# Token 384's row: four products in four column tiles of 32, copied out in four pieces

### What is the reference?

```python
k_n = k / (np.linalg.norm(k, axis=-1, keepdims=True) + 1e-06)
state = np.zeros((B, H, D, D), dtype=np.float32)
for t in range(S):
    kt, vt, bt = (k_n[:, :, t], v[:, :, t], beta[:, :, t, None])
    y[:, :, t] = np.einsum('bhd,bhde->bhe', q[:, :, t], state)
    v_old = np.einsum('bhde,bhd->bhe', state, kt)
    state = state + bt[:, :, :, None] * np.einsum('bhd,bhe->bhde', kt, vt - v_old)
...
x = attn_out.transpose(0, 2, 1, 3).reshape(B, S, H * D)
u = x + (x.transpose(0, 2, 1) @ U @ V).transpose(0, 2, 1)
x = u + np.maximum(u @ w_ch1, 0.0) @ w_ch2
X = np.fft.fft(np.fft.fft(x, axis=1), axis=2)
u = x + np.real(X)
un = (u - mean(u)) / np.sqrt(var(u) + 1e-06)
out = u + np.maximum(un @ w_ch1, 0.0) @ w_ch2
```

### What was edited?

Each group's four products go to partitions 0, 32, 64 and 96 of the bank, all to its columns 0 to 127 (96 of them used), where before they went to partition 0 at columns 0, 128, 256 and 384. Each has so a column tile of 32 of its own. The row is then on four partitions, and ScalarE copies it with four copies of 96 elements in place of one of 384; the semaphore counts up with the last of them.

```diff
@@ ScalarE: middle(c, g)
                 act.wait_ge(s_blank, 1)
                 act.wait_ge(s_mid[g], c % 2 + 1)
-                nc.scalar.copy(x_part_of(x_sb, NC - 1, 2 * (c % 2) + g)[0:1],
-                               pb[g][0:1].rearrange("p (h d) -> p h d", h=H)[:, :, 0:D]).then_inc(s_mid_out[g], 1)
+                for p in range(HP):
+                    last = nc.scalar.copy(
+                        x_part_of(x_sb, NC - 1, 2 * (c % 2) + g)[0:1, 2 * p:2 * p + 2],
+                        pb[g][32 * p:32 * p + 1, 0:C].rearrange("p (o d) -> p o d", d=DP)[:, :, 0:D])
+                last.then_inc(s_mid_out[g], 1)
@@ TensorE: middle(c, k, g)
                 for p in range(HP):
                     last = nc.tensor.matmul(
-                        pb[g][0:1, C * p:C * p + C].rearrange("p (o d) -> p o d", d=DP)[:, :, 0:D],
+                        pb[g][32 * p:32 * p + 1, 0:C].rearrange("p (o d) -> p o d", d=DP)[:, :, 0:D],
                         q_row[:, 2 * (c % 2) + g, p:p + 1], state[c % 2][:, g, p], start=True, stop=True)
                 last.then_inc(s_mid[g], 1)
```

### Where does the old version spend its time?

How to read it: one execution, slowest core, us unless ns; L and a number is a source line. 1 busy time by engine, 2 the same in 40 slices (tenths; PEclk the granted TensorE clock), 3 DMA queues, 4 the chain that set the end, 5 groups by cost and what they waited for, 6 DMA issues and landing times.

```text
span 1003.7 us, 25943 instructions
## 1 busy us (share of the span) xinstructions
PE 978.4 (97%) x11226; PEld 936.6 (93%) x11226; DVE 562.6 (56%) x1127; ACT 408.3 (41%) x798; POOL 161.9 (16%) x184
## 2 busy tenths in 40 slices
PE   4899999999999999999999999999999999999998
PEld 3688899888988999999999999999999999999998
DVE  7889889888887543223224353854445353444222
ACT  4788777877876432222122221332122112212111
POOL 5755555543431200000000000000000000000000
PEclk9999999999999999999999999999999999999999
DMA  6222222222121320000000100220100000010011
GB/s 140 56 55 56 56 56 56 56 56 56 41 54 34 111 64 1 1 1 1 1 1 1 56 1 1 96 64 1 42 30 2 22 27 24 1 41 25 8 34 38
DMA packets 80736, 36.68 MB, mean 37 GB/s; under 512 B 53304, under 2 KB 79856, under 8 KB 80624
## 3 DMA queue, kind: packets, MB, share of 16 engines
q1 hardware_dynamic: 80624, 35.02, 13.0%
HBM read 30.29 MB, written 7.13 MB: 37 GB/s over the span
## 4 chain that ended last, share of the span: by engine, by line
PE 95%; DVE 2%; issue 1%; ACT 1%; POOL 1%; DMA 0%; SPq 0%; DVEq 0%; POOLq 0%
PE xb L2056 12%; PE zb L2010 10%; PE zb L2012 10%; PE zb L2011 10%; PE xb L2167 6%; PE pb L2056 6%; PE xb L2060 6%; PE pb L2287 5%; PE zb L2147 3%; PE pb L2060 3%; PE cb L2211 3%; PE cb L2227 2%; PE cb L2200 2%; PE cb L2223 2%; PE cb L2184 1%; PE pb L2270 1%
## 5 line engine op out<-in xcount | busy, mean ns | idle before, releaser
L921 DVE SCALAR_TENSOR_TENSOR hid_l<-zb,hid_h 128x384 fp32r<-128x384 f32 x192 | 106.8, 556 | 340.2 <-ACT hid_h L1538 340.0
L1538 ACT ACTIVATE hid_h<-zb 128x384 fp32r<-128x384 f32 x192 | 94.3, 491 | 454.7 <-PE zb L2012 448.7
L2010 PE MATMUL zb<-act_h,w1h 128*128 128x384 f32 x576 | 193.0, 335 | 0.0
L2012 PE MATMUL zb<-act_h,w1l 128*128 128x384 f32 x576 | 192.7, 334 | 0.0
L2011 PE MATMUL zb<-act_l,w1h 128*128 128x384 f32 x576 | 192.5, 334 | 0.0
L2056 PE MATMUL xb<-w2h,hid_h 128*128 128x384 f32 x352 | 122.8, 349 | 0.0
L2056 PE MATMUL xb<-w2l,hid_h 128*128 128x384 f32 x352 | 118.1, 335 | 0.0
L1058 DVE CAST_PREDICATED zi<-merge_mask,zb 128x512 f16<-128x512 uint8 x144 | 99.9, 699 | 17.3 <-PE zb L2147 15.9
L2010 PEld LDWEIGHTS zb<-act_h,w1h 128*128 128x128 f32 x576 | 108.1, 188 | 0.5
L2011 PEld LDWEIGHTS zb<-act_l,w1h 128*128 128x128 f32 x576 | 108.1, 188 | 0.0
L2012 PEld LDWEIGHTS zb<-act_h,w1l 128*128 128x128 f32 x576 | 108.1, 188 | 0.0
(11 more groups left out here) (224 smaller groups left out, 1788.8 us busy)
## 6 DMA issues: line engine op xcount, KB each, us to landing
stage<-moe_w_ch SPq DMA_DIRECT2D x24, 384.0 KB, 3.1
kq_t<-q_t SPq DMA_DIRECT2D x24, 256.0 KB, 3.2
k_raw<-k SPq DMA_DIRECT2D x24, 192.0 KB, 3.0
v_in<-v SPq DMA_DIRECT2D x24, 192.0 KB, 2.7
y_mem<-x_sb SPq DMA_DIRECT2D x12, 192.0 KB, 6.6
out<-x_sb SPq DMA_DIRECT2D x12, 192.0 KB
out<-y_mem SPq DMA_DIRECT2D x8, 192.0 KB
stage<-c_dft_s SPq DMA_DIRECT2D x3, 385.0 KB, 3.1
```

Source lines behind the costliest of these rows:

```text
L921: nc.vector.scalar_tensor_tensor(hid_l[:, f % 2], up_b[f % 2][:, 0:HALF], 0.0, hid_h[:, f % 2], ALU.max, ALU.subtract).then_inc(m_hl, 1)
L1538: nc.scalar.activation(hid_h[:, f % 2], up_b[f % 2][:, 0:HALF], ACT.Relu).then_inc(m_hh, 1)
L2010: nc.tensor.matmul(bank, ah, bh, start=start, stop=False)
L2012: return nc.tensor.matmul(bank, al, bh, start=False, stop=stop)
```

### How fast was the old version?

| | before |
|---|---|
| time, median of 3 runs | 1006.0 us (1005.67 to 1006.18) |
| profiled execution, its own time | 1005.53 us |
| its span in the profile | 1003.7 us |
| PE busy | 978.4 us (97%) |
| DVE busy | 562.6 us (56%) |
| ACT busy | 408.3 us (41%) |
| PE's share of the chain that ended last | 95% |
| PE `middle` products, line 2241 | 32 records, starts from 192.9 to 220.0 us |
| ACT `middle` copies, line 1629 | 4, starts from 194.1 to 220.4 us |
| PE `middle` in the chain that ended last | 1.41 us from 193.01, 1.50 us from 218.77 |

### What was predicted before the run?

TensorE was taken to bound the kernel, ScalarE close behind; some 0.15 us lost in the first stretch and 0.3 us gained in the second sum to about 0.2 us faster, 1005.8 us, 8 times in 10 between 1004.8 and 1006.7 us.

### Did it help?

About level: a run takes 0.17% more time than it did.

The changed kernel takes 1007.62 us (median of 20 runs, 1007.14 to 1009.27) against 1006.0 us (20 runs, 1005.47 to 1006.72): the ratio is 1.0017, 95% interval 1.001 to 1.0023. It is slower by about 1.6 us.

A forecast was written before the change was run, and what follows sets the result against it.

The forecast's parts named there:

- A 96-wide copy should then cost about 0.145 us: ScalarE's row copies: four cost 0.58 us, 0.21 us more per group than one 384-wide copy, 0.42 us per stretch.
- strongest way to a slower end: Both stretches: small copies cost 0.25 us each, TensorE is held up about 1 us in each, 1008.1 us; slower by over 0.2%: 0.06.
- TensorE's freed 0.95 us: Products in four column tiles free some 0.95 us of TensorE per stretch, 1.9 us (0.19%) in all, at most.
- become a wait, and some 0.15 us are lost: First stretch: TensorE waits for the eviction behind the copies, ending about 195.9 but wanted by 195.73; some 0.15 us lost.
- ScalarE gains about 0.1 us: Second stretch: ScalarE's 0.48 us of waits for the products vanish, 0.42 us of longer copies come in.
- 0.3 us for TensorE: Second stretch: TensorE's own gain is mostly held back by the evictions that follow; 0.3 us is allowed for it.
- my estimate is about 0.5 us: TensorE's sixteen product records: 1.48 us on one column tile, 0.88 us alternating between two, about 0.5 us on four.

### Why was the prediction wrong?

The forecast was 1005.8 us, no change, between 1004.8 and 1006.7 us; the kernel took 1007.62 us against 1006.0 us.

**The main cause of the loss.** The four products of a group leave their row on partitions 0, 32, 64 and 96, and ScalarE's copies of them run one strictly after the other: a copy of 96 elements takes 0.23 us and the next begins 0.24 us after it. The row is made in two stretches, near 193 and near 220 us of the span. Eight such copies took 1.94 us in each, where two copies of 384 had taken 0.84 us in the first, and two things hang on them in TensorE's order: the key transposes, which want the bank, and the solver step that wants the eviction behind the copies. With the products put back in partition 0 and the row still copied in four pieces, the copies stepped by 0.13 us and the kernel took 1006.23 us. With the products put back and the copies alone reading the four partitions, they stepped by 0.24 us and it took 1007.63 us, the whole loss. With the products in tiles and all four copies reading partition 32, they stepped by 0.13 us again and it took 1006.09 us.

**The step that failed: "A 96-wide copy should then cost about 0.145 us", four per group in place of one 384-wide copy, 0.42 us more per stretch.** It was worked out from copies and evictions that all start at partition 0 and overlap the next by about 0.1 us. For pieces that start at one partition it was nearly right (0.13 us). It was carried over to pieces that each start at another partition, where the overlap is gone: 0.24 us each, 1.10 us more in the first stretch, and 0.11 us again since the eviction behind them no longer overlaps the last copy (1.96 us after the copies' start in place of 0.75 us). The prediction's strongest way to a slower end, 0.25 us per copy and 1008.1 us, had the price right; the range ended at 1006.7 us and left it out.

**First stretch: TensorE's freed 0.95 us "become a wait, and some 0.15 us are lost".** That the gain turns into a wait was right; the size and a part of the reason were not. ScalarE began its copies as late as before relative to the rest, so faster products could not help them, and TensorE waited for the bank (0.45 us) and for the eviction (0.73 us). With that eviction 1.21 us further behind the copies' start the stretch lost 0.96 us. But ScalarE is not the only engine close behind TensorE, as the prediction took it to be: with the tiles kept and one 384-wide copy per group (1005.75 us) the stretch neither lost nor gained, since TensorE then waited for a step of VectorE, `zi` (0.60 us), and its own step behind VectorE's next one, `x`, began 0.06 us after that was done, as it had before the change. Copies at no extra cost would not have brought the 0.95 us through.

**Second stretch: "ScalarE gains about 0.1 us", and 0.3 us for TensorE.** The prediction counted on two waits of ScalarE for the products, 0.20 and 0.28 us, to vanish. With the tiles and the single copy the stretch gained 0.42 us, but one wait of 0.17 us stayed, because the second group's products themselves waited 0.41 us for another step of VectorE, `x_t`. With the tiles and four copies from one partition, 0.13 us apart, it gained 0.06 us. That is near the prediction's own price, with about 0.1 us more at either end of the copies where the partition changes, so the 0.3 us was probably too much even at that price. With the pieces from four partitions it lost 0.64 us.

**The products, "my estimate is about 0.5 us" for the sixteen records of a stretch.** Right in the first: 0.51 us in place of 1.48 us. In the second the wait for `x_t` falls between the two groups, and they took 1.10 us in place of 1.57 us.

The Trainium skill, page "ScalarE: Activation LUTs", section "What ACT_TABLE_LOAD costs", says that back-to-back ACTIVATE instructions overlap by about 93 ns. The copies in these traces agree where consecutive copies start at the same partition (0.22 us long, 0.13 us apart) and not where the partition changes (0.23 us long, 0.24 us apart).

What stays open is why a change of the start partition stops the overlap; the runs show only when it does.

### What carries over to other kernels?

When a product is spread over column tiles, count what the eviction then costs: a result that lay on one partition comes back on four, and each piece is an instruction of its own. Here the tiles took about 1 us off TensorE's products in the first stretch and the copies cost ScalarE 1.1 us more there, on the path that TensorE waits for. Before a small instruction's cost is scaled down from wider ones, check whether the small ones will follow each other as the wide ones did: here those all started at one partition, and the pieces did not. And look for every engine that stands just behind the one that gets faster: here VectorE would have held the gain of the first stretch even without the pieces.

### What did the runs show of the hardware that was not expected?

In these runs a copy from PSUM on ScalarE overlaps the end of the copy ahead only if both start at the same partition of the source. Within one run, copies of 48 elements began 0.09 us after a copy from the same partition and 0.19 us after a copy from another; copies of 96 elements, in different runs, stepped by 0.13 and 0.24 us. With 192 elements from alternating partitions the step was 0.32 us, and a copy took 0.31 us. The same holds for an eviction of another PSUM bank that follows the copies in the first stretch: the eviction from partition 0 began 0.09 us before the last copy from partition 0 had ended (194.34 + 1.13 against 195.38), and 0.02 to 0.03 us after the last copy from partition 96 or 32 had (194.01 + 1.94 against 195.97, 194.37 + 1.15 against 195.55).

What counts is the last read of PSUM, and not the instruction just ahead. In the second stretch a cast that reads SBUF (`r_hi`) stands between the copies and the next eviction. In the changed kernel that cast began 0.09 us before the last copy, from partition 96, had ended (220.89 + 1.94 against 222.74); it was the eviction from partition 0 behind the cast that did not overlap it (222.74 + 0.51 against 223.27). Where all copies had come from partition 0, the eviction began 0.09 us before the cast had ended (221.11 + 0.51 against 221.53).
